# A fused attention and two-MLP kernel: two q buffers, a new order of loads, and the first batch's squares on ScalarE

### What is the reference?

```python
# q, k, v: (4, 4, 1088, 32); phi maps each head's 32 channels to 8*8 = 64 features
def phi(x):
    a = np.einsum('rd,bhsd->bhsr', S1, x)
    b = np.einsum('rd,bhsd->bhsr', S2, x)
    return np.einsum('bhsi,bhsj->bhsij', a, b).reshape(*x.shape[:-1], r * r)
kv = np.einsum('bhsf,bhsd->bhfd', phi(k), v);  z = np.sum(phi(k), axis=2)
x = einsum('bhsf,bhfd->bhsd', phi(q), kv) / (einsum('bhsf,bhf->bhs', phi(q), z)[..., None] + 1e-06)
# heads side by side: x is (4, 1088, 128)
xk = mu_k * x + (1 - mu_k) * x_prev;  xr = mu_r * x + (1 - mu_r) * x_prev   # x_prev: one token back
x = sigmoid(xr @ w_r) * (np.maximum(xk @ w_k, 0) ** 2 @ w_v)                # d_ff 1024
h = np.maximum(x @ w_in, 0);  u, v = h[..., :512], h[..., 512:]
v_n = (v - mean(v)) / sqrt(var(v) + 1e-06)
v_s = np.einsum('ts,bsd->btd', w_spatial, v_n) + b_spatial[None, :, None]   # w_spatial 1088 x 1088
out = (u * v_s) @ w_out
```

### Which lines change?

- `qraw` becomes two buffers used in turn, with a semaphore each. A q load waits for the features of the group two before it, where it had waited for those of the group before; the third group of the next batch is now loaded between the second and the third store.
- At the start the keys are the first loads of the sync queue; the small matrices S1 and S2 go to ScalarE's queue. `w_in`, `w_out` and the first rows of the spatial weights come ahead of `w_v` and `w_r`.
- v, `w_v` and `w_out` lie partition-major in memory, v padded to 9 whole tiles, and v is one transfer where it was two.
- All 24 squares of the first stage are made by ScalarE.
- The splits of `w_in` and `w_out` and the high part of the first spatial tile move into the lead; the other splits take other slots. In the lead both denominators are copied before both numerators.

```diff
@@ -64,7 +64,7 @@
 
 
 
-FIRST_SQUARES = "AD" * (UPS // 2)
+FIRST_SQUARES = "A" * UPS
 SQUARES = "".join("B" if at in (2, 4, 5, 6) else "S" for at in range(UPS))
 
 
@@ -86,10 +86,10 @@
 
 
 
-FIRST_HI = {0: "win", 1: "wout", 2: ("ws", 0), 4: ("ws", 1), 6: ("ws", 2), 8: ("ws", 3), 10: ("ws", 4),
-            12: ("ws", 5), 14: ("ws", 6), 16: ("ws", 7), 18: "both", 19: "bias", 20: "wv"}
-FIRST_LO = {0: "ones", 1: "win", 2: "wout", 3: ("ws", 0), 5: ("ws", 1), 7: ("ws", 2), 9: ("ws", 3), 11: ("ws", 4),
-            13: ("ws", 5), 15: ("ws", 6), 17: ("ws", 7), 19: "both", 20: "bias", 21: "wv"}
+FIRST_HI = {1: ("ws", 1), 4: ("ws", 2), 6: ("ws", 3), 7: ("ws", 4), 10: ("ws", 5), 13: ("ws", 6),
+            15: ("ws", 7), 18: "both", 19: "bias", 21: "wv"}
+FIRST_LO = {0: "ones", 1: ("ws", 0), 2: ("ws", 1), 5: ("ws", 2), 6: ("ws", 3), 7: ("ws", 4), 10: ("ws", 5),
+            14: ("ws", 6), 15: ("ws", 7), 18: "both", 20: "bias", 22: "wv"}
 
 WARM = 8
 HEAD = 2
@@ -315,7 +315,7 @@
                  put(f"xk1_{n}_lo", [P, GMAX], F32R, at=u_at + 4 * GMAX * (2 * n + 1))) for n in range(2)]
     kab = [put(f"kab{g}", [P, 2, 3, H * R], F32) for g in range(NG)]
 
-    qraw = put("qraw", [P, PAIRS, GMAX], F32)
+    qraws = [put(f"qraw{n}", [P, PAIRS, GMAX], F32) for n in range(2)]
     qf = put("qf", [P, GMAX], F32)
     xT = put("xT", [P, 1 + GMAX], F32)
     den = put("den", [P, GMAX], F32)
@@ -338,7 +338,7 @@
     KV_COL = (0, P)
 
     sem_names = """w_q w_k w_v w_r w_in w_out w_s w_sp0 w_sp1 w_sp2 w_sp3 w_sp4 w_sp5 w_sp6 w_sp7 w_sp8 w_b w_mu
-        k_first0 k_first1 k_first2 k_in v_in q_in ob_free
+        k_first0 k_first1 k_first2 k_in v_in q_in0 q_in1 ob_free
         a_full a_drained kv_full nd_full down_used s_full out_used
         wk_hi_set wk_lo_set win_hi_set win_lo_set wout_hi_set wout_lo_set wv_hi_set wv_lo_set
         wsp_hi wsp_lo both_hi both_lo bias_hi bias_lo
@@ -402,18 +402,17 @@
             load_v(b)
 
         def load_v(b):
-            sp.dma_start(vraw[:, 0:FULL, :], vx[b, 0:FULL * P, :].rearrange("(t p) c -> p t c", p=P)) \
-              .then_inc(sm["v_in"], 16)
-            sp.dma_start(vraw[0:HALFT, FULL, :], vx[b, FULL * P:S, :]).then_inc(sm["v_in"], 16)
+            sp.dma_start(vraw[:, :, :], vx[b]).then_inc(sm["v_in"], 16)
 
         def load_q(b, g):
 
             t0, n = tok(g)
-            wait(sp, sm["qf_set"], PAIRS * (b * NG + g))
+            G = b * NG + g
+            wait(sp, sm["qf_set"], PAIRS * (G - 1))
             for half in range(2):
-                sp.dma_start(qraw[64 * half:64 * half + 64, :, 0:n],
+                sp.dma_start(qraws[G % 2][64 * half:64 * half + 64, :, 0:n],
                              qT[b, :, t0:t0 + n].rearrange("(c r) t -> r c t", c=PAIRS)) \
-                  .then_inc(sm["q_in"], 16)
+                  .then_inc(sm[f"q_in{G % 2}"], 16)
 
         def store(i, g):
 
@@ -421,19 +420,18 @@
             wait(sp, sm["ob_set"], i * NG + g + 1 - NG)
             sp.dma_start(outT[i - 1, :, t0:t0 + n], ob[:, 0:n]).then_inc(sm["ob_free"], 16)
 
-        sp.dma_start(s_small[:, :], s12).then_inc(sm["w_s"], 16)
         for g in range(NG):
             t0, n = tok(g)
             sp.dma_start(kraw[:, t0:t0 + n], kT[0, :, t0:t0 + n]).then_inc(sm[f"k_first{g}"], 16)
         load_q(0, 0)
         load_v(0)
         sp.dma_start(raw_wk[:, :], w_k).then_inc(sm["w_k"], 16)
+        sp.dma_start(raw_win[:, :], w_in).then_inc(sm["w_in"], 16)
+        sp.dma_start(raw_wout[:, :, :], w_out).then_inc(sm["w_out"], 16)
+        sp.dma_start(raw_ws[0][:, :], wsT[0:P, :]).then_inc(sm["w_sp0"], 16)
+        sp.dma_start(raw_wv[:, :, :], w_v).then_inc(sm["w_v"], 16)
         sp.dma_start(wr[:, :], w_r).then_inc(sm["w_r"], 16)
-        sp.dma_start(raw_wv[:, :, :], w_v.rearrange("(j p) n -> p j n", p=P)).then_inc(sm["w_v"], 16)
-        sp.dma_start(raw_win[:, :], w_in).then_inc(sm["w_in"], 16)
-        sp.dma_start(raw_wout[:, :, :], w_out.rearrange("(j p) n -> p j n", p=P)).then_inc(sm["w_out"], 16)
-        for s in range(2):
-            sp.dma_start(raw_ws[s][:, :], wsT[P * s:P * s + P, :]).then_inc(sm[f"w_sp{s}"], 16)
+        sp.dma_start(raw_ws[1][:, :], wsT[P:2 * P, :]).then_inc(sm["w_sp1"], 16)
         load_q(0, 1)
         for s in range(2, FULL):
             sp.dma_start(raw_ws[s][:, :], wsT[P * s:P * s + P, :]).then_inc(sm[f"w_sp{s}"], 16)
@@ -444,15 +442,19 @@
 
         def body(i, kind):
             chain, spatial, lead = KINDS[kind]
-            load_q(i, 2)
             if lead:
                 load_q(i + 1, 0)
                 load_kv(i + 1)
                 load_q(i + 1, 1)
             if spatial:
-                for g in range(NG):
-                    store(i, g)
-
+                store(i, 0)
+                store(i, 1)
+            if lead:
+                load_q(i + 1, 2)
+            if spatial:
+                store(i, 2)
+
+        load_q(0, 2)
         body(0, "first")
         for i in range(1, B - 1):
             body(i, "full")
@@ -500,6 +502,7 @@
         def copy(dst, src):
             return sc.activation(dst, src, ACT.Copy)
 
+        act.dma_start(s_small[:, :], s12).then_inc(sm["w_s"], 16)
         act.dma_start(mu[:, :], x_mu).then_inc(sm["w_mu"], 16)
         act.sem_inc(sm["ob_free"], 16)
 
@@ -555,16 +558,23 @@
                 wait(act, sm["nd_full"], PAIRS * G + p - overlap(kind))
                 copy(pair_place(kind, p)[1][:, 0:n], pb[:, 0:n]).then_inc(sm["a_drained"], 1)
 
-            def q_out(G, n, p):
+            def den_copy(G, n, p):
 
                 act.wait_ge(sm["nd_full"], PAIRS * G + p + 1)
                 if p == 0:
+                    wait(act, sm["x_set"], G)
+                sc.activation(den[64 * p:64 * p + 64, 0:n], pair_place(kind, p)[0][64:128, 0:n], ACT.Copy, bias=1e-6) \
+                  .then_inc(sm["den_out"], 1)
+
+            def num_copy(G, n, p):
+
+                if p == 0:
                     act.wait_ge(sm["x_prev"], G + 1)
-                    wait(act, sm["x_set"], G)
-                from_bank = pair_place(kind, p)[0]
-                sc.activation(den[64 * p:64 * p + 64, 0:n], from_bank[64:128, 0:n], ACT.Copy, bias=1e-6) \
-                  .then_inc(sm["den_out"], 1)
-                copy(xT[64 * p:64 * p + 64, 1:1 + n], from_bank[0:64, 0:n]).then_inc(sm["nd_out"], 1)
+                copy(xT[64 * p:64 * p + 64, 1:1 + n], pair_place(kind, p)[0][0:64, 0:n]).then_inc(sm["nd_out"], 1)
+
+            def q_out(G, n, p):
+                den_copy(G, n, p)
+                num_copy(G, n, p)
 
             def mix_hi(G, n, g):
                 act.wait_ge(sm["mix_b"], 2 * G + 1)
@@ -645,8 +655,13 @@
                 q_b(0, n, -1, 0)
                 q_b(0, n, -1, 1)
                 weight_hi(wk[0][:, :], raw_wk[:, :], "w_k", 16, "wk_hi_set")
-                q_out(0, n, 0)
-                q_out(0, n, 1)
+                split_hi("win")
+                split_hi("wout")
+                for p in range(PAIRS):
+                    den_copy(0, n, p)
+                for p in range(PAIRS):
+                    num_copy(0, n, p)
+                split_hi(("ws", 0))
                 mix_hi(0, n, 0)
                 return
             if kind == "last":
@@ -943,10 +958,12 @@
                 q_features(n, -1, 1)
                 weight_lo(wk[1][:, :], raw_wk[:, :], wk[0][:, :], "wk_hi_set", 1, "wk_lo_set")
                 kv_mask()
+                split_lo("win")
                 divide(0, n, 0)
                 divide(0, n, 1)
                 mix_k(0, n, 0)
                 mix_lo(0, n, 0)
+                split_lo("wout")
                 return
             if kind == "last":
                 square(-1)
@@ -1067,7 +1084,7 @@
             def k_values(g):
 
                 if g == 0:
-                    pe.wait_ge(sm["v_in"], 32 * (kb + 1))
+                    pe.wait_ge(sm["v_in"], 16 * (kb + 1))
                     wait(pe, sm["nd_out"], kb * NG * PAIRS)
                 pe.wait_ge(sm["kp_set"], kb * NG + g + 1)
                 features = kp_first[g] if kind == "lead" else kp
@@ -1082,11 +1099,11 @@
             def q_expand(G, n, g, p):
 
                 if p == 0:
-                    pe.wait_ge(sm["q_in"], 32 * (G + 1))
+                    pe.wait_ge(sm[f"q_in{G % 2}"], 32 * (G // 2 + 1))
                     if lead and g == NG - 1:
                         pe.wait_ge(sm["kv_f_set"], kb + 1)
                 wait(pe, sm["nd_out"], PAIRS * G + p - overlap(kind))
-                a = pair_place(kind, p)[0]
+                a, qraw = pair_place(kind, p)[0], qraws[G % 2]
                 mm(a[:, 0:n], sq[0:64, 0, :], qraw[0:64, p, 0:n], start=True, stop=True)
                 pb = bank(("b", g, p))
                 mm(pb[:, 0:n], sq[64:128, 1, :], qraw[64:128, p, 0:n], start=True, stop=True) \
@@ -1297,13 +1314,16 @@
 
     c = np.ascontiguousarray
     v_tokens = v.transpose(0, 2, 1, 3).reshape(B, S, PAIRS, 2 * HD)
+    v_tiles = np.zeros((B, NT * P, PAIRS, VW), np.float32)
```

(6 more changed lines are left out.)

### What did one profiled run look like?

One profiled execution on the slowest core, in us unless ns is written; L12 is line 12 of the kernel. 1 busy time (PEld: TensorE's weight loads), 2 busy tenths in 40 slices (PEclk: granted clock), 3 DMA queues, 4 the chain that ended last, 5 costly groups with the idle time before them and its releaser, 6 DMA issues.

```text
span 530.9 us, 6937 instructions
## 1 busy us (share of the span) xinstructions
PE 474.9 (89%) x2588; PEld 421.9 (79%) x2588; DVE 309.2 (58%) x576; ACT 242.8 (46%) x516; POOL 74.5 (14%) x111
## 2 busy tenths in 40 slices
PE   7487877988699999898599999898999999899996
PEld 6254744766699999686499999877789999699996
DVE  5576867898245435899335533789956333783211
ACT  3276574867133433784423333386734332541221
POOL 0000000543000000164100000044500000470000
PEclk9898998999799999998989999999999999999999
DMA  8952110000400010000300002000000000000000
GB/s 234 353 147 69 48 30 0 26 1 3 113 1 0 1 37 24 14 26 1 107 7 2 1 0 61 0 19 19 1 1 1 16 0 16 13 1 1 15 16 12
DMA packets 14320, 19.09 MB, mean 36 GB/s; under 512 B 1360, under 2 KB 12368, under 8 KB 14288
## 3 DMA queue, kind: packets, MB, share of 16 engines
q1 hardware_dynamic: 14144, 18.66, 11.7%
q10 hardware_dynamic: 144, 0.00, 0.0%
HBM read 16.43 MB, written 2.23 MB: 35 GB/s over the span
## 4 chain that ended last, share of the span: by engine, by line
PE 66%; DVE 18%; ACT 7%; issue 4%; DMA 3%; SPq 1%; POOL 1%; DVEq 0%; ACTq 0%
PE bank L1041 18%; PE bank L1043 17%; PE bank L1042 17%; PE bank L1077 3%; PE bank L1090 3%; DVE den L819 3%; DVE val L911 2%; DVE k_lo L878 2%; PE bank L1100 2%; DMA kraw<-kT 2%; PE bank L1185 2%; PE bank L1124 2%; DVE bn L901 2%; PE bank L1186 2%; PE bank L1063 1%
## 5 line engine op out<-in xcount | busy, mean ns | idle before, releaser
L1041 PE MATMUL bank<-ws_hi,vn_hi 128*128 128x384 f32 (+1 forms) x384 | 130.5, 340 | 1.6 <-POOL vn_lo L483 1.2
L1042 PE MATMUL bank<-ws_lo,vn_hi 128*128 128x384 f32 (+1 forms) x384 | 127.6, 332 | 0.0
L1043 PE MATMUL bank<-ws_hi,vn_lo 128*128 128x384 f32 (+1 forms) x384 | 127.5, 332 | 0.0
L1041 PEld LDWEIGHTS bank<-ws_hi,vn_hi 128*128 128x128 f32 x384 | 73.5, 191 | 4.3 <-POOL vn_lo L483 2.1
L1042 PEld LDWEIGHTS bank<-ws_lo,vn_hi 128*128 128x128 f32 x384 | 73.6, 192 | 1.3
L1043 PEld LDWEIGHTS bank<-ws_hi,vn_lo 128*128 128x128 f32 x384 | 73.4, 191 | 0.0
L578 ACT ACTIVATE k<-bank 128x384 f32<-128x384 f32 (+1 forms) x96 | 45.0, 468 | 46.9 <-PE bank L1043 46.6
L476 POOL TENSOR_TENSOR rstd<-mv,scalars 128x1 f32<-128x1 f32 x36 | 8.2, 226 | 394.3 <-DVE mv L905 394.3
L615 ACT ACTIVATE u<-bank 128x384 f32<-128x384 f32 (+1 forms) x48 | 22.7, 473 | 89.1 <-PE bank L1043 89.0
L1041 PE MATMUL bank<-xk_hi,wk_hi 128*128 128x384 f32 (+1 forms) x96 | 41.3, 430 | 13.9 <-DVE xk_lo L845 13.9
L935 DVE TENSOR_TENSOR gt_lo<-gt,gt_hi 128x384 fp32r<-128x384 f32 (+1 forms) x48 | 25.6, 534 | 47.2 <-ACT gt_hi L501 47.2
(11 more groups left out here) (116 smaller groups left out, 916.8 us busy)
## 6 DMA issues: line engine op xcount, KB each, us to landing
ws<-wsT SPq DMA_DIRECT2D x8, 544.0 KB, 10.8
qraw<-qT SPq DMA_DIRECT2D x16, 192.0 KB, 3.4
vraw<-vx SPq DMA_DIRECT2D x4, 520.0 KB, 5.2
kraw<-kT SPq DMA_DIRECT2D x3, 544.0 KB, 4.5
outT<-ob SPq DMA_DIRECT2D x8, 192.0 KB, 1.9
qraw<-qT SPq DMA_DIRECT2D x8, 160.0 KB, 3.2
outT<-ob SPq DMA_DIRECT2D x4, 160.0 KB, 1.8
raw_both<-wsT SPq DMA_DIRECT2D x2, 272.0 KB, 16.1
```

The costliest lines, as they stand in the source:

```text
L1041: mm(dst, w[0], x[0], start=start, stop=False)
L1042: mm(dst, w[0], x[1], start=False, stop=False)
L1043: return mm(dst, w[1], x[0], start=False, stop=stop)
```

### How long did it take before?

| | before |
|---|---|
| median of 3 runs | 536.72 us (532.74 to 537.07) |
| profiled execution, its time | 533.05 us |
| its span | 530.9 us |
| mean granted TensorE clock | 0.97 of full speed |
| busy over the span | PE 474.9 us (89%), VectorE 309.2 (58%), ScalarE 242.8 (46%) |
| lead, 0 to 23.3 us | PE busy 13.1, VectorE 12.9, ScalarE 7.0; clock 0.96; DMA 277 GB/s |
| first stage, 23.3 to 93.9 us | PE busy 57.4, VectorE 50.8, ScalarE 44.3; clock 0.92; DMA 74 GB/s |
| the rest, 93.9 to 530.9 us | PE busy 404.4, VectorE 245.6, ScalarE 191.5; clock 0.98; DMA 17 GB/s |
| TensorE waiting for kraw in the rest | 11.7 us in 2 waits, the longest 5.9 |
| GpSimd's sixth vn_lo in the first full stage | starts 118.02, takes 1.29 us |

### What was expected?

It took TensorE as what matters: busy 404.4 of 437.0 us in the full batches, less so in the 94 us before. Gains 11.7 + 2 + 5 + 1 = 19.7 us, taken as 18.7 off 536.7, gave 518.0 us, between 511 and 526.

### Did it help?

Faster: a run takes 4.9% less time than it did.

| | before | after |
|---|---|---|
| median | 535.84 us (4 runs, 532.74 to 537.07) | 509.65 us (4 runs, 508.83 to 516.62) |
| profiled execution, its time and span | 533.05, 530.9 us | 510.09, 508.3 us |
| mean granted TensorE clock of it | 0.970 | 0.986 |

The ratio of after to before is 0.951, with a 95% interval of 0.946 to 0.957: 26.2 us less by the medians, 22.6 us less between the two profiled spans. One run of before was added since the forecast was made, so its median stands at 535.84.

The account below looks back on a forecast made before the run.

Parts of the forecast that it names:

- The main cause: Full batches, batches 1 and 2: with two q buffers kraw loads earlier and all 11.7 us of TensorE's kraw waits go.
- The clock behind the waits: Full batches: first matmuls behind the kraw wait run 0.52 us apiece against 0.34 elsewhere; 2 us gained for both places.
- The first batch: First batch: TensorE waits 9.8 us for VectorE's squares; ScalarE squares straight after its relu, counted as 5 us gained.
- The lead: Lead: TensorE's 1.1 us wait for v and 0.5 us by the new order before the denominators; counted as 1 us.
- What comes back as other waits: Whole kernel: some of the summed 19.7 us returns as waits of other engines, so 18.7 us is taken off.

### Why was the prediction right or wrong?

The forecast was 518.0 us, between 511 and 526, a gain of 18.7 us; the kernel came to 509.65 us, a gain of 26.2 us. The direction and the main mechanism were right and the size was short. Between the two profiled executions the gain is 22.6 us, 3.9 more than forecast, most of it in a clock term put too low; that alone would have left the time at 514.1, inside the range. What took it outside is another 3.6 us that only the medians show and that the forecast had no term for.

**The main cause, right.** Most of the gain lies in the two full batches: 256.2 us before, 239.1 after, 17.1 of the 22.6 us between the profiled spans. The sync queue held the load of the next batch's keys behind two q loads that waited for the q buffer, and TensorE stood 5.8 and 5.9 us before its key projection. The forecast let all 11.7 us go, and they went; TensorE's idle time in the two batches fell by 11.1 us. With two q buffers alone the kernel took 519.0 us (ratio 0.972) and the two batches 239.1 us; with the loads merely reordered and one buffer kept they took 239.2 us; with the whole change but the old q order they took 256.8 us. So it is the place of the key load in the queue, not the room for a second q tile.

**The clock behind the waits, mis-sized.** The forecast held that the matmuls just behind each wait run at half speed and counted 2 us for both places together; this is the term of the sum that was too small. TensorE was busy 234.6 us in the two batches before and 228.6 after, for the same 1304 matmuls: 6.0 us. Filling the same waits with 52 matmuls on constant data, with kraw as late as before, held the granted clock at 1.00 where it had been 0.50 and made the two batches 5.1 us shorter in spite of the added matmuls (in timed runs 529.6 us against 533.8), so the idle time is what lets the clock fall. The 2 us were counted from the few matmuls of 0.52 us seen after the first wait. By the lengths of the batches about 2 us lie behind each wait, and about 1.5 us where the clock had fallen a third time, at 243.4 us, behind a wait of 2.3 us.

**The first batch, right in size by luck.** The forecast gave 5 us to the squares, because TensorE waited 9.8 us for VectorE to make them. The first stage did get 4.7 us shorter, all of it idle time of TensorE (13.2 us before, 8.7 after). But the squares alone on ScalarE gained nothing in ten timed runs (534.4 us against 533.8), since the wait for xk_lo grew from 6.5 to 11.2 us. And with everything changed except the squares TensorE was idle 7.6 us there, no more than with them, though at a lower clock, which hides some waiting. The step that failed took a wait in the list for time that would come back; another wait stood just behind it. By the idle time, what paid was the rest of the change to the lead and the first stage: weight splits moved and spaced, loads in a new order. Which of those, no run here tells. One part stays open: with the squares put back the kernel took 515.9 us (ratio 0.957, against 0.951 for the whole change), its profiled first stage ran at a clock of 0.82 in place of 0.92, and whether the squares or chance did that is not shown.

**The lead, right.** 1 us was counted and 0.8 us came: v was there 0.4 us earlier and both denominators were complete 0.8 us earlier. The loads also went in fewer and larger packets (14320 before, 9136 after); no run has that alone.

**What comes back as other waits, about right.** The forecast took 1 us off for waits of other engines that would take the place of those removed. In the two full batches one wait grew, that for vn_bias, by 0.8 us. From the landmark of the final batch on, both kernels take the same 182.45 us.

**From the profile to the median, left out.** The profiled gains make 0.8 + 4.7 + 17.1 = 22.6 us, and the medians say 26.2. The forecast subtracted a gain read in one execution from a median 3.7 us above that execution, as if every execution of before would gain the same. The median of before lies 2.8 us above the time of its profiled execution, that after 0.4 us below. That this is the clock as well is only argued. The profiled execution of before had a mean clock of 0.970, the timed ones beside the experiments 0.955 to 0.977, and three of the four after the change 0.986 to 0.989. The share of time at half clock is twice what is missing to 1, so 0.965 in place of 0.970 is 5 us more at half clock, or up to 2.7 us of time. But the recorded mean clock does not follow the time in every run of before, since its record can begin late, and no run isolates it. It may lie ahead of the full batches: with only the order of the q loads put back, the kernel was 10.6 us faster than before in timed runs (527.2 us against 537.8), and 5.3 us by the first landmark of the profiles. The cause of these 3.6 us stays open.

### What carries over to other kernels?

A load that waits in an issue queue holds all those behind it, so read for each late load what stood before it in the queue; moving one line can be worth a buffer. A wait of the matmul engine can cost its length and a stretch at half clock behind it, here 5.8 us and then about 2, so add that stretch, and look for it behind shorter waits too. One profiled execution is not the median: where they stood 3.7 us apart, the range had to allow for it. When a chain runs across several engines, freeing the one that a wait names helps only until the next link, here from the squares to xk_lo.

### What did the runs show of the hardware?

The granted clock can fall in one execution and not in another after the same idle time. In the kernel before, TensorE was busy 1.61 of the 3.90 us ahead of 243.4, with one wait of 2.29 us, and the clock then went to 0.51:

```profile
239.50:243.40 3.90, 1.61 (x9) 1.23 (x8) 3.06 (x7) 1.42 (x3) 0.00 (x0) 1.00 0.00 0
243.40:246.80 3.40, 3.40 (x11) 2.15 (x10) 3.33 (x6) 2.02 (x4) 2.52 (x3) 0.51 0.00 0
```

After the change the same instructions stood as far apart, and it stayed at 1.00:

```profile
226.20:230.10 3.90, 1.61 (x9) 1.23 (x8) 3.06 (x7) 1.42 (x3) 0.00 (x0) 1.00 0.00 0
230.10:233.50 3.40, 3.40 (x20) 2.66 (x19) 3.33 (x6) 2.40 (x6) 2.54 (x3) 1.00 0.00 0
```

The 3.4 us after it held 20 matmuls in place of 11. The Trainium skill, "TensorE: Matmul & The Clock Gate", in its part on the HAM clock gate, says that the phase of the gate at the start of a kernel varies, so that the same kernel sees more or fewer matmuls at the low clock. The two traces here are alike in the middle of a kernel, with 0.51 and 1.00 after equal gaps; that the phase is the reason they do not show.

In the run with two q buffers alone TensorE worked at half speed through the lead, though 512-column warm-up matmuls stood in front as in all these kernels. Its k-values matmuls, then those of the kernel before:

```profile
11.60 8.13 PE L1078 MATMUL bank<-vraw,kp 128*128 128x65 f32 x36
```

```profile
10.11 4.37 PE L1077 MATMUL bank<-vraw,kp 128*128 128x65 f32 x36 [1.09 <-DMA vraw<-vx]
```

36 matmuls in 8.13 us and in 4.37 us; the first `up` came at 29.55 us in place of 23.31. The profiled executions of the runs with the squares alone and with the reordered loads alone began in the same way, with the first `up` at 29.55 us in both. The profile gives a clock of 1.00 there, because its record of the clock begins later in that execution; the durations of the matmuls, not the clock column, told it. The same page of the Trainium skill has the throttled state as the default that activity releases. A lead that begins at 1.2 GHz agrees, but that it stayed there does not: between 4.89 and 22.00 us of that execution TensorE was busy 16.33 of 17.11 us, and its matmuls still took twice as long.
